# Channel attention with two gated MLPs: VectorE takes the reciprocal of tau behind its last chunk instead of between the first two

**Profile.** How to read it: one execution, slowest core, us unless ns; L and a number is a source line. 1 busy time by engine, 2 the same in 40 slices (tenths; PEclk the granted TensorE clock), 3 DMA queues, 4 the chain that set the end, 5 groups by cost and what they waited for, 6 DMA issues and landing times.

```text
span 1179.6 us, 14401 instructions
## 1 busy us (share of the span) xinstructions
PE 1160.5 (98%) x5270; PEld 972.2 (82%) x5270; DVE 581.0 (49%) x854; ACT 490.3 (42%) x802; POOL 46.3 (4%) x40
## 2 busy tenths in 40 slices
PE   7999999999999999999999999999999999999998
PEld 6877788888888888888888888888888888888998
DVE  6967535535535534544543543553553553553443
ACT  6764434433433533433433443442443443343342
POOL 0128200000000000000000000000000000000000
PEclk8999999999999999999999999999999999999999
DMA  8840001001000000000000000100100100000000
GB/s 304 316 138 19 1 1 36 1 1 36 0 0 24 11 0 18 18 0 18 18 0 16 20 0 0 36 0 0 36 0 0 31 0 0 18 1 1 19 1 14
DMA packets 59257, 33.90 MB, mean 29 GB/s; under 512 B 50528, under 2 KB 54368, under 8 KB 59232
## 3 DMA queue, kind: packets, MB, share of 16 engines
q1 hardware_dynamic: 58512, 32.38, 9.0%
q10 hardware_dynamic: 720, 1.18, 0.3%
HBM read 27.39 MB, written 6.16 MB: 28 GB/s over the span
## 4 chain that ended last, share of the span: by engine, by line
PE 93%; DVE 3%; ACT 2%; DMA 1%; issue 1%; ACTq 0%; DVEq 0%
PE ps L883 53%; PE pair L917 20%; PE y L917 16%; PE ps L774 2%; DVE act_full L698 1%; DMA tau_t<-in_tau 1%; PE ps L780 1%; PE ps L782 1%; DVE act_lo L687 1%; ACT act_hi L506 1%; PE y L861 0%; ACT wout_hi L475 0%; PE pair L861 0%; DVE val_hi L671 0%; DVE gate_hi L671 0%
## 5 line engine op out<-in xcount | busy, mean ns | idle before, releaser
L506 ACT ACTIVATE act_hi<-act_full 128x512 fp32r<-128x512 f32 (+1 forms) x336 | 209.4, 623 | 370.1 <-DVE act_full L707 207.4
L687 DVE TENSOR_TENSOR act_lo<-act_full,act_hi 128x512 fp32r<-128x512 f32 (+1 forms) x336 | 233.5, 695 | 233.2 <-ACT act_hi L506 233.2
L707 DVE TENSOR_TENSOR act_full<-factor,ps 128x512 f32<-128x512 f32 (+1 forms) x144 | 97.4, 676 | 228.0 <-PE ps L883 227.8
L698 DVE SCALAR_TENSOR_TENSOR act_full<-factor,ps 128x512 f32<-128x512 f32 (+1 forms) x192 | 129.3, 673 | 103.9 <-ACT factor L492 102.8
L492 ACT ACTIVATE factor<-ps 128x512 f32<-128x512 f32 (+1 forms) x192 | 112.9, 588 | 133.9 <-PE ps L883 133.9
L917 PE MATMUL pair<-act_hi,mid_hi 128*128 128x512 f32 (+1 forms) x384 | 148.9, 388 | 3.6 <-DVE act_lo L687 3.5
L917 PE MATMUL pair<-act_hi,mid_lo 128*128 128x512 f32 (+1 forms) x384 | 148.2, 386 | 0.0
L883 PE MATMUL ps<-vt_hi,eff_hi 128*128 128x512 f32 (+1 forms) x384 | 147.9, 385 | 0.0
L883 PE MATMUL ps<-vt_hi,eff_lo 128*128 128x512 f32 (+1 forms) x384 | 147.7, 385 | 0.0
L917 PE MATMUL pair<-act_lo,mid_hi 128*128 128x512 f32 (+1 forms) x384 | 146.2, 386 | 0.0
L883 PE MATMUL ps<-vt_lo,eff_hi 128*128 128x512 f32 (+1 forms) x384 | 145.9, 385 | 0.0
(11 more groups left out here) (107 smaller groups left out, 1308.4 us busy)
## 6 DMA issues: line engine op xcount, KB each, us to landing
v_nat<-in_v SPq DMA_DIRECT2D x44, 128.0 KB, 2.5
out<-y_nat SPq DMA_DIRECT2D x44, 128.0 KB, 2.1
k_raw<-in_k SPq DMA_DIRECT2D x10, 512.0 KB, 6.8
q_raw<-in_q SPq DMA_DIRECT2D x9, 512.0 KB, 7.5
win_raw<-in_moe_w_in SPq DMA_DIRECT2D x8, 256.0 KB, 7.8
mid_raw<-in_moe_w_out SPq DMA_DIRECT2D x4, 512.0 KB, 8.2
gate_raw<-in_moe_w_gate SPq DMA_DIRECT2D x2, 768.0 KB, 4.9
val_raw<-in_moe_w_val SPq DMA_DIRECT2D x2, 768.0 KB, 4.9
```

What stands on the lines that cost most here:

```text
L506: nc.scalar.activation(act_hi[:, slot, 0:w], act_full[t % 2][:, 0:w], ACT.Copy)\
L687: nc.vector.tensor_tensor(act_lo[:, slot, 0:w], act_full[t % 2][:, 0:w], act_hi[:, slot, 0:w].bitcast(F32), ALU.subtract)\
L698: nc.vector.scalar_tensor_tensor(act_full[t % 2][:, 0:w], factor[:, 0:w], 1.0, H[bank_of(b)][:, 0:w], ALU.min, ALU.mult)\
L707: nc.vector.tensor_tensor(act_full[t % 2][:, 0:w], factor[:, 0:w], H[bank_of(b + 1)][:, 0:w], ALU.mult)\
```

**Starting point.**

| what | before |
|---|---|
| time, median of three runs | 1180.9 us |
| profiled execution, its own time | 1181.39 us |
| its span | 1179.6 us |
| TensorE busy | 1160.5 us (98%) |
| VectorE busy | 581.0 us (49%) |
| ScalarE busy | 490.3 us (42%) |
| chain that ended last, PE's share | 93% |
| chain, line `DMA tau_t<-in_tau` | 1% |

**Computes.**

```python
def _attn_ref(q, k, v, tau):
    qn = q / (np.linalg.norm(q, axis=1, keepdims=True) + 1e-06)
    kn = k / (np.linalg.norm(k, axis=1, keepdims=True) + 1e-06)
    s = kn.transpose(0, 2, 1) @ qn / tau
    s = s - s.max(-1, keepdims=True)
    a = np.exp(s)
    a /= a.sum(-1, keepdims=True) + 1e-09
    return (v @ a).astype(np.float32)

def _moe_ref(x, w_in, w_out):
    h = x @ w_in
    return (h * np.clip(h + 3.0, 0.0, 6.0) / 6.0 @ w_out)

def _moe2_ref(x, w_gate, w_val, w_out):
    g = x @ w_gate
    return (g * (1.0 / (1.0 + np.exp(-g))) * (x @ w_val) @ w_out)
```

**Change tried.** VectorE's wait for tau and the reciprocal that follows it move from behind the first chunk to behind the loop over all chunks, ahead of the folding of the sums. The load of tau stays where it was, and the reader of inv_tau too.

```diff
                 looped = c - len(FIRST)
                 if 0 <= looped < LOOPED and looped % 2:
                     win_remainder(looped // 2)
-                if c == 0:
-                    dve.wait_ge(tau_loaded, 16)
-                    step(nc.vector.reciprocal(inv_tau[:, :], tau_t[:, :]))
-
-
+
+
+            dve.wait_ge(tau_loaded, 16)
+            step(nc.vector.reciprocal(inv_tau[:, :], tau_t[:, :]))
             total = q_sq[(CHUNKS - 1) % SQUARES]
             dve.wait_ge(sums_updated, CHUNKS)
             nc.vector.tensor_tensor(total[:, 0:2, :], total[:, 0:2, :], total[:, 2:4, :],
```

**Forecast.** The prediction took the stage to run at TensorE's pace, with transfers the next limit: -4.7 us for the earlier start, +0.1 us for the reciprocal, loads perhaps a few tenths, taken as -4.5 us; 1176.4 us, range 1175.3 to 1178.4.

**Outcome.** The kernel needs nearly the same time, 0.44% less.

The changed kernel takes 1175.13 us (median of five runs, 1174.09 to 1175.26), the kernel before in the same comparison 1180.31 us. The ratio is 0.9956, with a 95% interval of 0.9942 to 0.9971: 5.2 us less. The forecast was 1176.4 us with a range down to 1175.3, counted from 1180.9 us, that is 4.5 us less and at most 5.6. The direction was right and the gain is 0.7 us larger than forecast. The time lies 0.2 us under the range; the gain itself would lie inside it, since the kernel before measured 0.6 us less here than in the three runs from which the forecast started.

What follows compares the result with a forecast made beforehand.

Steps and rivals of the forecast that it cites:

- not all of the wait comes back: VectorE's 6.38 us wait for tau goes, but transfers limit next; fourth chunk's cut ends about 13.7 instead of 18.44 us: -4.7 us.
- the gain is carried to the end: First stage: TensorE and VectorE busy all 10.00 us of a 10 us stretch; a later start is carried to its end.
- Two small charges: Reciprocal behind the last chunk adds at most 0.16 us, taken as +0.1 us; chunk loads may take back a few tenths.
- The way to the other side: TensorE's clock stays at its lower level through the next two chunks: about 1182.5 us; held unlikely, slower given 0.02.

**Why the prediction was right in direction and too small in size.**

**The main cause.** The first stage takes q and k in 14 chunks, and VectorE takes its work in the order of the program. Before the change it stood 6.38 us between its first two chunks, although ScalarE had rounded the second one by 6.57 us, until tau's load of 0.5 KB, issued behind four loads of q on the same queue, landed 9.74 us after its issue. The value is read only some 47 us later. Without that wait VectorE starts the fourth chunk at 11.11 us instead of 16.09 (15.68 in a second profile of the kernel before), and that is 5.0 (4.6) us, the bulk of the gain. It is shown, not only argued: with the wait put back behind the third chunk, so that this start came at 12.28 us, the kernel took 1176.77 us; with the reciprocal left in its old place and only tau's load issued earlier, it took 1176.87 us, the start being at 12.76. The place of the reciprocal in the order thus costs little by itself: in that kernel VectorE began its second chunk at 6.38 us, with the change at 6.11. What it waited for was the cost. The Trainium skill says in "DMA: Bandwidth & Descriptors", Queues, rings and completion order, that on each DMA engine descriptors are consumed in ring order; the trace agrees, since half a kilobyte took 9.74 us behind four loads, and 5.0 us when it was issued behind only the first of them.

**That not all of the wait comes back: right.** The prediction said that the next limit would be the fourth chunk's keys and queries, and that its cut would end at 13.7 us. It ended at 13.48. The keys were what held VectorE, and they reached ScalarE at 9.95 us, 0.5 us earlier than in the profile from which the forecast was made; that is no effect of the change, since in a second profile of the kernel before it was 9.83 us. The queries were rounded by 12.02 us, 0.24 us before VectorE came to them. Of this term, -4.7 us were forecast; the cut's end came 4.96 us earlier than in the first profile of before, and the chunk's start 4.57 us earlier than in the second.

**That the gain is carried to the end: right, but not for the reason given.** In eight profiles the time from VectorE's cut of the last chunk to the end of the span was 1127.3 to 1127.5 us, whatever had happened before. The prediction said that the stage runs at TensorE's pace. VectorE ran from the fourth chunk to the thirteenth in 33.0 us both before (16.09 to 49.11) and after (11.11 to 44.14), at its own pace. TensorE took the fourth chunk 7.4 us earlier after the change (20.89 against 13.53 us), while VectorE's start on the last chunk came 6.2 us earlier in the same two profiles.

**The step that failed: the sum had no term for TensorE's lag.** The prediction took a TensorE row at 18.54 us for its start on the fourth chunk. It was the start on the third, which has two token tiles and so four 512-wide matmuls, at 18.54, 19.49, 19.96 and 20.43 us. The fourth chunk follows at 20.89, 2.45 us after its cut had ended:

```profile
13.83 0.79 PE L774 MATMUL ps<-parts 128*128 128x512 f32 x1 [4.74 <-DVE parts L567]
...
20.89 0.40 PE L774 MATMUL ps<-parts 128*128 128x512 f32 x1
```

TensorE had idled 4.74 us during VectorE's wait, its granted clock fell to 0.50, the lower of the two levels, until about 19.6 us, and its second and third chunk were late and in part slow. It then worked without a gap, at some 3.73 us per chunk, but didn't make the lag good. The rounded parts have three slots, so ScalarE may round the last chunk only when TensorE has used the eleventh. There the lag came out: ScalarE waited 2.02 us, VectorE 1.16 us. In a second profile of the kernel before TensorE took the fourth chunk 1.78 us after its cut, and VectorE waited 0.51 us: 0.67 us less lag, 0.65 us less wait. After the change TensorE takes the fourth chunk at 13.53 us, as soon as it is cut, and VectorE doesn't wait ahead of the last. From the fourth chunk to the last it is 34.83 us with the change and 36.08 (35.44 in the second profile) before: 1.25 (0.6) us that the prediction lacked. With the second profile, whose own time of 1180.35 us is close to the median of before, the account closes: 4.57 + 0.61 = 5.18 us, and 5.2 us were measured. That a lag of TensorE does reach the end is shown by the changed kernel with TensorE alone given more filler behind its second chunk, which put its third chunk 6.0 us later: it took 1178.47 us, 3.3 us more, and VectorE waited 1.34 us ahead of the sixth chunk and 1.55 us ahead of the last.

**Two small charges that were not due.** The reciprocal in its new place was charged with 0.1 us; it lies in the time between the last sum and the fold, which is 1.26 us with and without it. The loads were charged with another 0.1 us in the total; after the change neither ScalarE nor VectorE waits for a load behind the fourth chunk's, at 417 GB/s from 20 to 30 us. Together: the forecast gain of 4.5 us lacked 0.6 us for the lag and 0.2 us for these charges, and held 0.1 us too much for the earlier start (4.7 against 4.57 us), which gives 5.2. Another 0.6 us of the distance between 1176.4 and 1175.13 us is no matter of the mechanism: the forecast started from 1180.9 us, and the kernel before measured 1180.31 us beside the changed one.

**The way to the other side, TensorE's clock staying low.** It did not happen: the granted clock was 1.00 throughout 12.4 to 20 us. The clock is also not the main cost of the kernel before: with TensorE's pause filled in three portions, the clock at 1.00 and VectorE still waiting for tau, the kernel took 1179.67 us against 1180.71, 1.0 us less with an interval that ends at no difference. How much of the lag was the slow clock and how much the late start was not separated. Part of it varies from execution to execution. The first chunk's first matmul took 0.79 us in the first profile of the kernel before, as long as the matmul at 13.83 us with the clock at 0.50, and 0.50 us in the second:

```profile
5.73 0.79 PE L774 MATMUL ps<-parts 128*128 128x512 f32 x1 [0.95 <-DVE parts L567]
5.71 0.50 PE L774 MATMUL ps<-parts 128*128 128x512 f32 x1 [1.27 <-DVE parts L567]
```

The Trainium skill says in "TensorE: Matmul & The Clock Gate", What's actually happening, of how many matmuls run at the low clock at a kernel's start: "And it's run-variable". These two rows agree, by their lengths; the granted clock of the profile reads 1.00 at both.

**What to carry to other kernels.**

A wait on an in-order engine costs what stands behind it, not what it guards: put a small operand's wait next to its first reader, and look at when its load lands, not at its size. When such a wait goes, look for the engines that fell behind during it; their lag can come out much later, at a buffer wait near the end of the stage, and it belongs in the sum. Moving the small load ahead of large ones instead wasn't free here: the load behind it came late, and 3.7 us were gained instead of 5.2.

**What the runs showed of the hardware that was not expected.**

- With tau's 0.5 KB load issued one place ahead of it, the 256 KB load of the second chunk's queries, issued 0.5 us later, landed 7.23 us after its issue; in the kernel before it had landed within 4.8 us (issued at 1.18, used at 5.95 us). In that profile the DMA engines moved 129 GB/s from 4 to 6 us, against 330 and 335 GB/s in the two profiles of the kernel before. Why isn't known.
- With its load issued alike and the reciprocal between the first two chunks, tau reached VectorE at 9.7 to 12.4 us in four profiles (VectorE's wait being 3.74, 5.83, 5.99 and 6.38 us), so the cost of that wait differs between executions. The kernel before took 1177.76 to 1182.5 us in 24 executions, the changed one 1174.09 to 1175.26 in five.
- TensorE's granted clock fell to its lower level around an idle of 2.32 us in one profile (0.56 from 14 to 16 us, the idle ending at 13.27) and of 2.77 us in another (0.50 from 12 to 14 us, the idle ending at 10.34), and stayed at 1.00 after an idle of 1.37 us in a third.
